# Moving scheduled steps of a linear-attention stage among expert-layer matmuls: later prefix transposes, and a third slot with wider-spaced transposes and later score steps

### Which function is being tuned?

```python
# q, k, v, a_re, a_im: (4, 8, 768, 48)
mag = sqrt(a_re**2 + a_im**2)
scale = minimum(mag, 0.999) / (mag + 1e-6)
for t in range(768):              # per batch and head; S is 48x48, complex
    S = (a[t] * scale[t])[:, None] * S + outer(k[t], v[t])
    y[t] = q[t] @ real(S)
x = y as 3072 tokens x 384
h = silu(x @ w_gate) * (x @ w_val)            # 384 -> 1536
x = h @ w_out                                 # 1536 -> 384
h = maximum(maximum(x @ w1, x @ w2), x @ w3)  # 384 -> 768
out = h @ moe2_w_out                          # 768 -> 384
```

### What does the change do?

Only places in the order change; no instruction is added or dropped. `pre` goes from 8.8 to 9.5 places behind `bp`, with `c0` to `c2`, `rk` and `rq` 0.5 to 0.7 later, and the estimate `turned` of the end of the rotation 0.5 later. The phases `a0` to `d5` of a slot are allowed 1.2 places behind `turned` instead of 2.2. In the third slot the `T` steps stand 1.2 places apart instead of 0.8, everything from `B` 0 and the score steps to `Y` is 4.1 places later, and `d2` to `d6` and `a2` are up to 4.1 later. The fourth slot's attention starts 3.0 instead of 2.0 places into its window.

```diff
--- before.py
+++ after.py
@@ -115,11 +115,13 @@
     return [(start + at, a) for at, a in steps]
 
 
-def attention():
-
-    steps = [(0.2, ("T", 0)), (0.6, ("T", 1)), (1.4, ("T", 2)), (2.2, ("T", 3)), (3.0, ("T", 4)), (3.8, ("T", 5))]
-    steps += [(2.6, "M"), (2.65, "W"), (5.0, ("B", 0)), *score_steps(5.5, 1.9, 3.0)]
-    return steps + [(21.2, ("K", 0)), (21.5, ("K", 1)), (21.9, ("K", 2)), (23.2, "U"), (24.9, ("Y", 0)), (25.5, ("Y", 1))]
+def attention(every=0.8, wait=0.0):
+
+    steps = [(0.2, ("T", 0)), *((every * i - 0.2, ("T", i)) for i in range(1, TURNS))]
+    steps += [(1.0 + 2 * every, "M"), (1.05 + 2 * every, "W")]
+    late = ((5.0, ("B", 0)), *score_steps(5.5, 1.9, 3.0), (21.2, ("K", 0)), (21.5, ("K", 1)), (21.9, ("K", 2)), (23.2, "U"),
+            (24.9, ("Y", 0)), (25.5, ("Y", 1)))
+    return steps + [(wait + at, a) for at, a in late]
 
 
 def phases(first):
@@ -131,8 +133,8 @@
 
 def factors(local, on_dve):
 
-    steps = [(local, "bp"), (local + 8.8, "pre"), (local + 9.2, "c0"), (local + 10.8, "c1"), (local + 12.4, "c2")]
-    return steps + ([(local + 12.45, "rk"), (local + 12.5, "rq")] if on_dve else [])
+    steps = [(local, "bp"), (local + 9.5, "pre"), (local + 9.9, "c0"), (local + 11.4, "c1"), (local + 12.9, "c2")]
+    return steps + ([(local + 12.95, "rk"), (local + 13.0, "rq")] if on_dve else [])
 
 
 def order(lag=0.0):
@@ -149,20 +151,20 @@
     put(1, [(-54.0, "a0"), (-47.0, "d0"), (-46.9, "a1")])
     start, turned = 0.0, 0.0
     for p in range(EARLY, TOTAL):
-        shift = 2.0 if p == EARLY + 1 else 0.0
-        put(p, [(start + shift + at, a) for at, a in attention()])
+        shift = 3.0 if p == EARLY + 1 else 0.0
+        put(p, [(start + shift + at, a) for at, a in (attention(1.2, 4.1) if p == EARLY else attention())])
         if p == EARLY:
-            put(p, [(1.5, "a0"), (1.55, "d0"), (1.6, "d1"), (1.7, "a1"), (2.7, "d2"), (2.8, "d3"), (2.9, "unit"), (3.4, "a2"),
-                    (3.5, "d4"), (3.6, "d5")])
+            put(p, [(1.5, "a0"), (1.55, "d0"), (1.6, "d1"), (1.7, "a1"), (3.6, "d2"), (3.7, "d3"), (3.8, "unit"), (4.9, "a2"),
+                    (5.0, "d4"), (5.1, "d5")])
             local = 10.8
         elif p + 1 < TOTAL:
-            first = max(turned + 2.2, start - sum(parts(f) for f in MOE_FILLS[(p + 1) % QUADS]) + 22.0)
+            first = max(turned + 1.2, start - sum(parts(f) for f in MOE_FILLS[(p + 1) % QUADS]) + 22.0)
             put(p, phases(first))
             local = max(first + 10.6, start + 4.6)
         if p + 1 < TOTAL:
             on_dve = p + 1 <= LAST_ROTATED_BY_DVE
-            put(p, [(max(local - 5.5, start + shift + 6.2), "d6"), *factors(local, on_dve)])
-            turned = local + (14.0 if on_dve else 16.2)
+            put(p, [(max(local - 5.5, start + shift + (10.3 if p == EARLY else 6.2)), "d6"), *factors(local, on_dve)])
+            turned = local + (14.5 if on_dve else 16.7)
         start += sum(parts(f) for f in MOE_FILLS[p % QUADS])
     start = 0.0
     for p in range(EARLY, TOTAL + QUADS):
```

### What does the profiler show before the change?

How to read it: one execution, slowest core, us unless ns; L and a number is a source line. 1 busy time by engine, 2 the same in 40 slices (tenths; PEclk the granted TensorE clock), 3 DMA queues, 4 the chain that set the end, 5 groups by cost and what they waited for, 6 DMA issues and landing times.

```text
span 1358.1 us, 28940 instructions
## 1 busy us (share of the span) xinstructions
PE 1239.7 (91%) x12040; PEld 787.0 (58%) x12040; DVE 836.1 (62%) x1237; ACT 544.9 (40%) x1146; POOL 520.1 (38%) x690
## 2 busy tenths in 40 slices
PE   0476789999999999999999999999999999999999
PEld 0365556566565656656565656666565656666555
DVE  7988685675948567664957667664957666341101
ACT  2434543536362354526362354526362352421100
POOL 1505062544435252743636372743636372000000
PEclk9977789999999999999999999999999999999999
DMA  3941100101000201010010201010010100000000
GB/s 83 208 173 27 42 13 30 25 25 39 21 25 2 65 7 43 13 36 27 2 44 2 65 7 42 13 36 27 1 45 1 56 8 1 10 1 19 0 0 18
DMA packets 55522, 44.32 MB, mean 33 GB/s; under 512 B 39904, under 2 KB 45280, under 8 KB 55392
## 3 DMA queue, kind: packets, MB, share of 16 engines
q1 hardware_dynamic: 51936, 37.76, 11.0%
q10 hardware_dynamic: 3456, 4.72, 1.0%
HBM read 37.75 MB, written 7.08 MB: 33 GB/s over the span
## 4 chain that ended last, share of the span: by engine, by line
PE 42%; POOL 14%; ACT 5%; DVE 3%; issue 3%; ACTq 0%; DVEq 0%; POOLq 0%
PE mo L567 13%; PE mo L553 10%; PE mo L560 6%; PE mo L574 6%; POOL bp_tmp L409 4%; POOL bp L412 3%; POOL bp L413 2%; ACT MT L827 2%; PE sc L674 1%; POOL chain_tmp L385 1%; PE sc L651 1%; POOL un L386 1%; POOL bp_tmp L400 1%; PE tr L664 1%; PE tr L694 1%
## 5 line engine op out<-in xcount | busy, mean ns | idle before, releaser
L567 PE MATMUL mo<-x2T,w_sb 128*128 128x384 f32 x864 | 298.9, 494 | 0.0
L567 PEld LDWEIGHTS mo<-x2T,w_sb 128*128 128x128 f32 x864 | 158.0, 190 | 97.8 <-issue 1.2
L553 PE MATMUL mo<-xT,wv_sb 128*128 128x384 f32 x576 | 209.2, 500 | 0.0
L553 PE MATMUL mo<-xT,wg_sb 128*128 128x384 f32 x576 | 203.8, 490 | 0.2 <-DVE xT L1069 0.2
L560 PE MATMUL mo<-h,wo_sb 128*128 128x384 f32 x576 | 200.1, 492 | 0.0
L553 PEld LDWEIGHTS mo<-xT,wg_sb 128*128 128x128 f32 x576 | 108.0, 192 | 69.8 <-issue 1.6
L977 DVE TENSOR_TENSOR QT<-QT,MB 96x768 f32<-96x768 f32 x96 | 113.1, 1178 | 50.3 <-PE sc L645 26.4
L560 PEld LDWEIGHTS mo<-h,wo_sb 128*128 128x128 f32 x576 | 105.4, 191 | 63.3 <-issue 2.5
L553 PEld LDWEIGHTS mo<-xT,wv_sb 128*128 128x128 f32 x576 | 103.3, 191 | 57.2 <-issue 1.1
L967 DVE TENSOR_TENSOR KT<-KT,MB 96x768 f32<-96x768 f32 x96 | 121.1, 1262 | 3.4
L843 ACT COPY MK<-KT 96x768 f32<-96x768 f32 x80 | 73.9, 923 | 117.4 <-DVE KT L967 115.8
(11 more groups left out here) (149 smaller groups left out, 1831.4 us busy)
## 6 DMA issues: line engine op xcount, KB each, us to landing
kn<-in_k_dram SPq DMA_DIRECT2D x16, 288.0 KB, 4.2
qn<-in_q_dram SPq DMA_DIRECT2D x16, 288.0 KB, 4.2
out_dram<-x2T ACTq DMA_DIRECT2D x24, 192.0 KB, 1.9
un<-in_a_re_dram SPq DMA_DIRECT2D x15, 288.0 KB, 3.2
un<-in_a_im_dram SPq DMA_DIRECT2D x15, 288.0 KB, 3.4
w_sb<-in_moe_w_dram SPq DMA_DIRECT2D x3, 1152.0 KB, 13.0
v_turned<-in_v_dram SPq DMA_DIRECT2D x8, 288.0 KB
vc<-in_v_dram SPq DMA_DIRECT2D x32, 72.0 KB, 2.3
```

Of the source, the lines that this page charges most:

```text
L553: last = nc.tensor.matmul(mo[bank][:, 0:TOK], w[:, c, g * P:(g + 1) * P], xT[:, c, :], start=c == 0, stop=c == KM - 1)
L567: last = nc.tensor.matmul(mo[bank][:, 0:TOK], w3_sb[i][:, c, g * P:(g + 1) * P], x2T[:, c, :], start=c == 0, stop=c == KM - 1)
```

### What were the times without the change?

| | before |
|---|---|
| time, median of 3 runs | 1360.63 us (1359.5 to 1361.07) |
| profiled execution, its own time | 1359.9 us |
| span of the profile | 1358.1 us |
| TensorE busy | 1239.7 us (91%) |
| VectorE busy | 836.1 us (62%) |
| ScalarE busy | 544.9 us (40%) |
| GpSimd busy | 520.1 us (38%) |
| mean granted TensorE clock | 0.976 |

### What happened to the run time?

New time over old: 0.9971, so close to no change.

The changed kernel takes 1356.33 us, the median of 6 runs (1355.16 to 1359.93), against 1360.70 us before: a ratio of 0.9971, 95% interval 0.9960 to 0.9981. It is faster by 0.3%, some 4 us, where 22 us were forecast.

The account below looks back on a forecast made before the run. From about 180 us TensorE was taken as the limit, so only its waits and lost clock count. The terms 9.5 + 9.4 + 3 gave about 22 us, or 1338.6 us; predicted was 1338.5 us, between 1331 and 1348.

Parts of the forecast that it names:

- The waits that the forecast named: TensorE's waits at the prefix transposes (10.2 us), in the third slot (3.0 and 4.0 us) and fourth slot (2.4 us).
- The prefix transposes: TensorE waits there for GpSimd's scan, 10.2 us in 11 waits; 0.7 places more should cover them, worth 9.5 us.
- The third slot: Fills 4.1 places ahead of the score steps cover 7.0 us of idle, regain 4.4 us of clock: 9.4 us net.
- a remainder: In the third slot, 2 us taken off the 11.4 us term.
- The fourth slot: ScalarE's phases end before its transposes begin, removing TensorE's 2.4 us wait at a clock of 0.91 after: 3 us.
- its way to no gain: ScalarE's stall for loads grows 2 us in each of 13 slots: 1364 us; chance of slower 0.03.

### Why was the prediction wrong?

The measured gain was 4.4 us (1360.70 to 1356.33), the forecast 22.1 us (1338.5 us, range 1331 to 1348). The waits that the forecast named went or shrank. Two new waits, both made by the same change, took 21.6 us back: with the phases at their places of before, and seven of the eleven steps of the fourth slot's local products left out on GpSimd, the changed kernel took 1334.73 us. The main cause is that the steps `d2`, `d3` and `unit` on VectorE came to stand in front of a maximum that TensorE waits for, at 13.3 us; the second is that TensorE now waits for GpSimd's block products, at 8.3 to 9.0 us.

**The prefix transposes.** This step, the first term, said that 0.7 places of delay, one fill part being about 2.05 us, cover every wait of at most 1.4 us, and put 9.5 us on it. The mechanism held and the size was low: with only this part made the kernel took 1345.42 us against 1360.92, 15.5 us less. The 10.2 us of waits went, and so did 2.2 us of waits of late score steps for k (L651, 1.24 and 1.01 us) that stood behind two of them. Part of the rest is that such waits cost more than their length: in the kernel before, one of its tiles (617.67 to 770.50 us, from output projection to output projection) took 152.8 us, with that part of the change 150.4, though only two waits of 0.55 and 1.37 us went, at a granted clock of 1.00. Why it cost more is open. The two profiled spans differ by 14.5 us.

**The third slot.** The step said that the 4.1 places put 8 us of fills in front of the score steps and so fill 7.0 us of idle and win back 4.4 us of clock, less 2 us for a remainder, 9.4 us in all. The idle before the first score step did go, and the clock stays at 1.00 up to 190 us. What failed is the jump from a filled wait to a gained microsecond. It took TensorE alone for the limit, and did not ask when GpSimd has the local products that the next transpose on TensorE needs. They are ready 35.3 us behind the first fill, nearly as before (36.6 us), their transpose kept its place at 10.8, and nothing in the change makes them ready much sooner. TensorE comes there 9.2 us sooner, in part because two score steps that stood in front of that transpose stand behind it now. It waits 6.94 us, and loses about 2 us more in a fill that takes 4.09 instead of 2.10 us at a clock of 0.50. With seven of the eleven product steps left out, the changed kernel took 1347.38 us instead of 1356.33: this wait and its clock cost 9.0 us. The remainder was sized too low as well: 3.0 us of waits are left in the stretch, 1.71 of them new, for a PSUM bank that VectorE hands back.

**The fourth slot.** The step said that its phases end before its transposes begin, worth 3 us. The 2.4 us wait is gone from the trace and the clock from 240 to 250 us is 1.00. With the phases put back, the third and fourth slot's changes together are worth 2.35 us (1345.42 to 1343.07) while the GpSimd wait stands, and 10.7 us (1345.42 to 1334.73) once it is away; the prediction had 12.4. The fourth slot's share was not measured alone. So the parts come to 26.2 us without the two new waits, and that the forecast of 22 lies near it is in part luck: the prefix term was 6 us too low, the other two together 1.7 too high.

**The phases 0.5 to 1.0 places earlier.** The change lets the steps that prepare the decay factors start closer behind the rotation. This is the part with no term in the sum, and the largest loss. The prediction named it only as its way to no gain, and with another mechanism: ScalarE's wait for the loads. That wait did grow, from 3.4 us in one to 21.6 us in nine, but ScalarE had the slack. In each of the four tile ends that lost time, ScalarE waits 3.0 to 3.1 us for the load, and the copy that follows on it still waits 1.16 to 1.27 us for TensorE; no wait of TensorE for ScalarE grew from 300 us on (5.5 us in six, before and after). What cost time was the order on VectorE: `d2` to `unit`, 5.1 us, moved from just behind the last maximum into `h` to in front of it. The output projection needs that maximum, and only its own first part, 2.1 us of TensorE, lies between the last fill that the maximum reads and the part that waits. With 1.7 instead of 1.2 behind `turned`, which restores the phases' places of before and keeps all else, the kernel took 1343.07 us instead of 1356.33. So 13.3 us went there: 7.6 us of waits in four tiles, and the clock, which fell to 0.86 from 770 to 782 us. The two tile ends with waits of 2.12 and 2.13 us lost 4.1 us each, and those with 1.67 us lost 1.9 us each. The remaining 1.2 us is one wait for a late score step at 302.24 us.

So the main cause of the small gain is one constant, 1.2 for 2.2, at 13.3 us; the second is the transposed block products that kept their place, at 8.3 us with the phases put back and 9.0 without. In both, the prediction went by the waits in the trace of before and never walked through the new order to see what follows what.

The granted clock in these stretches goes with the idle time in front of it: 6.94 us of waiting, then 0.50 from 196 to 201 us. The Trainium skill, in "TensorE: Matmul & The Clock Gate", section "What's actually happening", puts it that "the default state is throttled, and activity releases the throttle", with a slow level of 1.2 GHz and a full one of 2.4 GHz. The trace agrees where the wait is long, with the 4.09 us fill against 2.10: that wait is paid for twice. After the waits of 1.67 us the stretches from 617 to 629 and from 924 to 936 us show 1.00.

### What carries over to other kernels?

In a kernel whose engines all run one static order, list, for each step that moves, which step it passes on each engine, and who waits for the one passed: 0.3 places of margin decided 13 us here. When a wait is filled, ask what the engine reaches next and when its producer on another engine is done, counted from a point that the change leaves alone; if the producer does not move, the saved time is waited for again. And price a part of a bundled change by making it alone: the prefix part was worth 15.5 us and hidden behind a whole worth 4.4.

### What did the runs show of the hardware?

In the changed kernel a wait of 2.12 us in front of an output projection cost 4.1 us, with the clock at 0.86 over the 12 us after it, while one of 1.67 us in the same place cost 1.9 us with the clock at 1.00; each happened twice. Half a microsecond more of waiting went with double the price. And the time from the start to the first expert fill varies between executions (157.6 us before, 160.6 us after, 156.4 us with the phases put back, the same two slots standing in front of it each time). In the execution with 160.6 the granted clock was 0.50 from 155 to 160 us; in the kernel before it was 0.74 from 155 to 157 and 1.00 from 157 on. So one profiled execution against another can hide a gain of 3 us.
